# Top-32 selection in an attention and expert kernel: whole rows against paired row halves

### What does this kernel compute?

```python
scores = scale * np.matmul(q, k.transpose(0, 1, 3, 2))
kth = np.partition(scores, -top_k, axis=-1)[..., -top_k:-top_k + 1]
mask = scores >= kth
scores = np.where(mask, scores, -1000000000.0)
scores = scores - np.max(scores, axis=-1, keepdims=True)
attn = np.exp(scores)
attn = attn / (np.sum(attn, axis=-1, keepdims=True) + 1e-09)
return np.matmul(attn, v).astype(np.float32)
...
        for s in range(S):
            fresh_e = int(np.argmax(logits[b, s]))
            if s == 0 or local_gate[b, s] < 0.5:
                e = fresh_e
            else:
                e = prev_e if prev_e >= 0 else fresh_e
            prev_e = e
            ...
            h = np.maximum(x[b, s] @ w1[e], 0.0)
            out[b, s] = p[e] * (h @ w2[e])
```

### What was edited?

Each row of 576 scores is taken as two halves of 288. VectorE forms the larger of each pair (`larger_halves`); GpSimd forms the smaller as the integer sum of both bit patterns less the larger's (`smaller_halves`). The 32 largest of the larger half and the 16 largest of the smaller half are selected, with four and two rounds. The 32nd largest of the row is then the largest of 17 pairwise minima (`merge`, `threshold`). One instruction makes the edges of a whole group. The sum is issued on GpSimd two groups ahead, behind the subtractions. The arrays of the late expert routing move from a work buffer and buffers of their own into `s_sb`.

```diff
-CHAIN = GROUP * (2 * ROUNDS - 1)
+UPPER = ROUNDS
+LOWER = ROUNDS // 2
+TOPS = TOPK + 1 + TOPK // 2
+CHAIN = GROUP * (2 * UPPER - 1 + 2 * LOWER - 1)
...
+            def best(g, j, low, rnd):
+                at = low * (TOPK + 1) + 8 * rnd
+                dve.max(top[:, g % 2, j, at:at + 8], half_at(g, j, low, rnd)).then_inc(chain, 1)
...
+            def larger_halves(g):
+
+                a, b = halves_at(g)
+                hold(dve, evac, BIAS + GROUP * (g + 1))
+                dve.tensor_tensor(pair[:, 0, :, :], a, b, ALU.max).then_inc(upper_done, GROUP)
+
+            def merge(g, j0=0, j1=GROUP, done=0):
+
+                a = top[:, g % 2, j0:j1, TOPK // 2 - 1:TOPK]
+                step, n = a.ap[-1]
+                a = bass.AP(a.tensor, a.offset + step * (n - 1), [*a.ap[:-1], [-step, n]])
+                hold(dve, chain, CHAIN * g + (done or CHAIN))
+                dve.tensor_tensor(cuts[:, j0:j1, :], a, top[:, g % 2, j0:j1, TOPK:TOPS], ALU.min).then_inc(cuts_done, 1)
+
+            def threshold(g, j0=0, j1=GROUP):
...
+                dve.tensor_reduce(kth[:, g % 2, j0:j1], cuts[:, j0:j1, :], AX.X, ALU.max).then_inc(kth_done, 1)
+
+            def first_best(g):
...
+                    best(g, j, 0, 0)
+                    if g > 0 and j == 0:
+                        merge(g - 1)
+                    if g > 0 and j == 1:
+                        threshold(g - 1)
...
+                    first_best(g)
...
+                    behind(g, 18)
+                    for j in range(GROUP):
+                        strike(g, j, 0, 2)
+                    larger_halves(g + 1)
+                    behind(g, 21)
+                    for j in range(GROUP):
+                        best(g, j, 1, 1)
+                    behind(g, 24)
+                    for j in range(GROUP):
+                        best(g, j, 0, 3)
+                    routes(3)
...
+            def smaller_halves(g):
+
+                a, b = (x.bitcast(I32) for x in halves_at(g))
+                larger, smaller = (pair[:, at, :, :].bitcast(I32) for at in (0, 2 + g % 2))
+                hold(pool, evac, BIAS + GROUP * (g + 1))
+                pool.tensor_tensor(smaller, a, b, ALU.add).then_inc(summed, 1)
+                hold(pool, summed, g + 1)
+                hold(pool, upper_done, GROUP * (g + 1))
+                pool.tensor_tensor(smaller, smaller, larger, ALU.subtract).then_inc(lower_done, 1)
...
-                    edges(0)
+                    edges(GROUP - final)
...
-                    edges(1)
                     subtract(0)
-                    if not final:
-                        edges(2)
                     subtract(1)
                     if not final:
                         subtract(2)
                     early_moves(GROUPS * (r - 2) + k)
+                    if GROUPS * r + k + 2 < TILES // GROUP:
+                        smaller_halves(GROUPS * r + k + 2)
                     if k < GROUPS - 1:
                         biases(r, k + 1)
```

More of the change, by code:

```diff
@@ L96, in build @@
         s_sb = sb("s_sb", [P, RING * S])
-        work = sb("work", [P, GROUP, S])
+        pair = sb("pair", [P, 4, GROUP, HALF])
         p_sb = sb("p_sb", [P, GROUP * SP_])
@@ L100, in build @@
         oT_sb = sb("oT_sb", [P, GROUP * P])
-        top = sb("top", [P, 2, GROUP, ROUNDS, 8])
+        top = sb("top", [P, 2, GROUP, TOPS])
+        cuts = sb("cuts", [P, GROUP, TOPK // 2 + 1])
+        kth = sb("kth", [P, 2, GROUP])
         nmax = sb("nmax", [P, 2, GROUP])
@@ L143, in build, with late_at @@
         tok_sb = sb("tok_sb", [P, 3, COLS])
[L144 to L150, removed]
+        late_bf = s_sb[:, :].bitcast(BF16)
+        def late_at(at, n):
+            return late_bf[:, at * COLS:(at + n) * COLS].rearrange("p (c n) -> p c n", c=COLS)
+        lane_of = late_at(0, P)
+        at_tile = late_at(P, NTA)
+        token_marks = late_at(P + NTA, 2 * NTA)
+        gate_marks = late_at(P + 3 * NTA, 3 * NTA)
+        gate_bits = late_bf[:, (P + 6 * NTA) * COLS:(P + 6 * NTA + 3) * COLS].rearrange("p (n c) -> p n c", n=3)
+        gate_rest = s_sb[:, (P + 6 * NTA + 4) * COLS // 2:(P + 6 * NTA + 6) * COLS // 2]
+        passed = s_sb[0:1, (P + 6 * NTA + 6) * COLS // 2:(P + 6 * NTA + 6) * COLS // 2 + 32 * E].rearrange(
+            "p (t e) -> p t e", e=E)
         tiles = sb("tiles", [P, E])
@@ L153, in build @@
         below_it = sb("below_it", [P, E])
-        passed = sb("passed", [1, 32, E])
         expert_of = sb("expert_of", [1, 32])
@@ L181, in p_at, with halves_at @@
             return p_sb[:, slot * SP_:(slot + 1) * SP_]
+        def halves_at(g):
+            at = GROUP * g % RING
+            both = s_sb[:, at * S:(at + GROUP) * S].rearrange("p (g h n) -> p g h n", g=GROUP, h=2)
+            return both[:, :, 0, :], both[:, :, 1, :]
         lane_row = small_sb[:, 0:P]
@@ L207, in build @@
         chain = sem("chain")
+        upper_done = sem("upper_done")
+        summed = sem("summed")
+        lower_done = sem("lower_done")
+        cuts_done = sem("cuts_done")
+        kth_done = sem("kth_done")
         nmax_done = sem("nmax_done")
@@ L785, in below @@
                 t = 2 * TPU * r + n
-                act.wait_ge(edge_done, BIAS + t + 1)
+                act.wait_ge(edge_done, GROUPS * r + k + 1)
                 hold(act, turned, BIAS + t - GROUP + 1)
@@ L989, in _ @@
             dve.memset(ones[:, :], 1.0)
+            dve.memset(top[:, :, :, TOPK:TOPK + 1], -NEG)
             dve.memset(lg_all[:, :], 0.0).then_inc(zeroed, 1)
@@ L996, in reciprocals, with half_at @@
                 dve.reciprocal(rinv[:, par, :], psum_eps[:, par, :]).then_inc(rinv_done, 1)
[L998 to L1004, removed]
+            def half_at(g, j, low, rnd):
+                return pair[:, 2 + g % 2 if low else min(rnd, 1), j, :]
+            def best(g, j, low, rnd):
+                at = low * (TOPK + 1) + 8 * rnd
+                dve.max(top[:, g % 2, j, at:at + 8], half_at(g, j, low, rnd)).then_inc(chain, 1)
@@ new lines, in strike, with behind @@
+            def strike(g, j, low, rnd):
+                at = low * (TOPK + 1) + 8 * rnd
+                dve.match_replace(half_at(g, j, low, rnd + 1), top[:, g % 2, j, at:at + 8], half_at(g, j, low, rnd),
+                                  NEG).then_inc(chain, 1)
+            def behind(g, n):
+                hold(dve, chain, CHAIN * g + n)
+            def larger_halves(g):
+                a, b = halves_at(g)
+                hold(dve, evac, BIAS + GROUP * (g + 1))
+                dve.tensor_tensor(pair[:, 0, :, :], a, b, ALU.max).then_inc(upper_done, GROUP)
@@ new lines, in merge @@
+            def merge(g, j0=0, j1=GROUP, done=0):
[5 more added lines that the diff above has]
+            def threshold(g, j0=0, j1=GROUP):
+                hold(dve, cuts_done, g + 1 + j0 // (GROUP - 1))
+                if g > 1:
+                    hold(dve, edge_done, g - 1)
+                dve.tensor_reduce(kth[:, g % 2, j0:j1], cuts[:, j0:j1, :], AX.X, ALU.max).then_inc(kth_done, 1)
@@ L1006, in largest @@
+            def first_best(g):
+                if g > 1:
+                    hold(dve, nmax_done, g - 1)
+                for j in range(GROUP):
+                    hold(dve, upper_done, GROUP * g + (j + 1 if g == 0 else GROUP))
+                    best(g, j, 0, 0)
[3 more added lines that the diff above has]
+                        threshold(g - 1)
             def largest(r, first):
                 for k in range(GROUPS):
-                    if isinstance(r, int) and GROUPS * r + k == TILES // GROUP - 1:
+                    g = GROUPS * r + k
+                    if g == TILES // GROUP - 1:
@@ L1010, in largest @@
                         break
[L1011 to L1034, removed]
@@ L1035, in largest, with routes @@
+                    def routes(rnd):
+                        if rnd == 1 and g > 1:
+                            reciprocals(g - 2, k % 2)
                         if routed(r) is not None:
                             early_routes(routed(r), k, rnd)
+                    if g == 0:
+                        a, b = halves_at(0)
+                        for j in range(GROUP):
+                            dve.wait_ge(evac, BIAS + j + 1)
+                            dve.tensor_tensor(pair[:, 0, j, :], a[:, j, :], b[:, j, :], ALU.max).then_inc(upper_done, 1)
@@ new lines, in largest @@
+                    first_best(g)
+                    behind(g, 2)
+                    strike(g, 0, 0, 0)
+                    strike(g, 1, 0, 0)
+                    behind(g, 3)
+                    strike(g, 2, 0, 0)
+                    behind(g, 5)
+                    best(g, 0, 0, 1)
+                    best(g, 1, 0, 1)
+                    behind(g, 6)
+                    best(g, 2, 0, 1)
+                    routes(0)
+                    behind(g, 8)
+                    strike(g, 0, 0, 1)
@@ new lines, in largest @@
+                    strike(g, 1, 0, 1)
```

(93 more changed lines are left out.)

### Where does the old version spend its time?

The page is one execution under the profiler, slowest core; times in us unless marked ns, Lnnn a source line. Parts: engine busy times, 40 slices in busy tenths (PEclk is TensorE's granted clock), DMA queues, the critical chain, the costliest instruction groups (busy, mean ns, idle before and its releaser), DMA issues.

```text
span 940.3 us, 16056 instructions
## 1 busy us (share of the span) xinstructions
PE 776.7 (83%) x4434; PEld 418.5 (45%) x4435; DVE 759.8 (81%) x1668; ACT 515.7 (55%) x1074; POOL 332.7 (35%) x553
## 2 busy tenths in 40 slices
PE   3677657766699989876998998679998889999995
PEld 1344435444444444444444444444444444444442
DVE  7999999999999999999999999999999441111100
ACT  3666666656577777665777677576776401111110
POOL 1343433424343543434353534254453221010111
PEclk7666586767699999976999999879999999999998
DMA  3091101021208777842287769215779562854820
GB/s 127 17 394 38 40 14 53 1 67 37 75 10 325 290 312 293 305 167 76 96 326 306 287 233 362 107 60 194 273 298 347 227 258 90 328 222 194 328 80 24
DMA packets 23456, 171.13 MB, mean 182 GB/s; under 512 B 5259, under 2 KB 6539, under 8 KB 15184
## 3 DMA queue, kind: packets, MB, share of 16 engines
q10 hardware_dynamic: 6624, 96.47, 26.0%
q1 hardware_dynamic: 12912, 62.43, 17.8%
q0 software_dynamic: 3840, 11.28, 3.2%
HBM read 160.73 MB, written 10.75 MB: 182 GB/s over the span
## 4 chain that ended last, share of the span: by engine, by line
DVE 39%; issue 29%; PE 27%; ACT 2%; DMA 1%; POOL 1%; DVEq 0%; ACTq 0%; POOLq 0%
DVE top L1025 21%; DVE work L1033 14%; PE ps L706 8%; PE ps L711 8%; PE ps L562 2%; PE ps L553 2%; PE ps L427 2%; PE ps L456 1%; PE ps L417 1%; PE ps L696 1%; ACT p_sb L795 1%; DVE rinv L996 1%; PE ps L688 1%; POOL p_sb L1367 1%; ACT pT_sb L803 1%
## 5 line engine op out<-in xcount | busy, mean ns | idle before, releaser
L1025 DVE MAX8 top<-work 128x8 f32<-128x576 f32 x423 | 293.0, 753 | 0.9 <-DVE gates L1121 0.5
L427 PE MATMUL ps<-id_sb,p_sb 128*128 128x128 f32 x720 | 130.5, 322 | 120.1 <-ACT p_sb L795 120.1
L1367 POOL TENSOR_TENSOR p_sb<-s_sb,p_sb 128x576 f32<-128x576 f32 x143 | 202.2, 1414 | 64.9 <-ACT p_sb L788 45.6
L1033 DVE MATCH_REPLACE8 work<-top,work 128x576 f32<-128x576 f32 x282 | 207.3, 750 | 0.0
L427 PEld LDWEIGHTS ps<-id_sb,p_sb 128*128 128x128 f32 x720 | 93.9, 164 | 170.6 <-issue 169.5
L788 ACT ACTIVATE p_sb<-s_sb,edge 128x576 f32<-128x576 f32 x143 | 108.3, 770 | 78.0 <-POOL edge L1362 77.5
L1362 POOL TENSOR_SCALAR edge<-top 128x1 f32<-128x1 f32 x143 | 30.6, 214 | 332.5 <-DVE top L1025 322.5
L803 ACT ACTIVATE pT_sb<-ps 128x640 f32<-128x640 f32 x144 | 101.1, 702 | 84.8 <-PE ps L427 81.3
L417 PE MATMUL ps<-qk_sb 64*128 64x288 f32 (+1 forms) x640 | 128.6, 534 | 5.8 <-DMA qk_sb<-in_qk 4.1
L1258 DVE TENSOR_SCALAR moe<-ps 128x512 f32<-128x512 f32 x22 | 15.2, 692 | 137.9 <-PE ps L706 137.9
L456 PE MATMUL ps<-pT_sb,v_sb 128*64 128x64 f32 (+5 forms) x1152 | 112.9, 354 | 12.1 <-ACT pT_sb L803 12.1
(11 more groups left out here) (150 smaller groups left out, 680.2 us busy)
## 6 DMA issues: line engine op xcount, KB each, us to landing
w_sb<-in_w ACTq DMA_DIRECT2D x46, 2048.0 KB, 11.1
w_sb<-in_w SPq DMA_DIRECT2D x18, 2048.0 KB, 12.7
qk_sb<-in_qk SPq DMA_DIRECT2D x15, 864.0 KB, 4.9
v_sb<-in_v SPq DMA_DIRECT2D x16, 320.0 KB, 3.4
x_dram<-w_sb SPq DMA_DIRECT2D x3, 1024.0 KB, 4.8
qk_sb<-in_qk SPq DMA_DIRECT2D x2, 432.0 KB, 3.5
x_dram<-w_sb SPq DMA_DIRECT2D x1, 768.0 KB, 9.8
x_dram<-w_sb SPq DMA_DIRECT2D x6, 64.0 KB, 4.9
```

Source lines behind the costliest of these rows:

```text
L427: mm = pe.transpose(ps[:, bank + c // 4, (c % 4) * P:(c % 4 + 1) * P], p_at(n % GROUP)[:, c * P:(c + 1) * P], id_sb[:, :])
L1025: dve.max(top[:, par, j, rnd, :], src).then_inc(chain, 1)
L1033: dve.match_replace(work[:, j, :], top[:, par, j, rnd, :], src, NEG).then_inc(chain, 1)
L1367: pool.tensor_tensor(p_at(j)[:, 0:S], s_at((GROUP * k + j) % RING), p_at(j)[:, 0:S], ALU.subtract).then_inc(added, 1)
```

### How fast was the old version?

| | us |
|---|---|
| median of three runs | 945.18 |
| span of the profiled execution | 940.3 |
| TensorE matmul busy | 776.7 (83%) |
| VectorE busy | 759.8 (81%) |
| ScalarE busy | 515.7 (55%) |
| GpSimd busy | 332.7 (35%) |
| VectorE busy between 130 and 700 us | 567.7 of 570 |
| TensorE busy between 130 and 250 us, granted clock 0.72 | 78.8 of 120 |
| TensorE busy between 250 and 400 us, granted clock 0.96 | 137.9 of 150 |
| VectorE busy between 720 and 940 us | 48.4 of 220 |

### What was expected?

It took VectorE to bound the attention stage, with GpSimd's passes taking back much of some 57 us. Savings of 15 us early, 0.1 us in each of 31 later groups and some 2 us in the last gave 928 us, range 898 to 960.

### Did it help?

New time over old: 1.0065, so slower.

The changed kernel took 950.36 us (median of five runs, 949.52 to 952.12) against 945.18 us (943.37 to 946.4) before: a ratio of 1.0065, 95% interval 1.0048 to 1.0082. The change made the kernel slower by 5 us. The profiled executions span 948.6 us after and 940.3 us before. In every run with both figures the span is 1.7 to 2.1 us shorter than the time, so the profiled execution of the kernel before, whose 940.3 us are its span and not its time, was some 3 us faster than its median, and that of the changed kernel was its median run. Sums taken from the two profiles therefore overstate the loss by about 3 us.

What follows compares the result with a forecast made beforehand.

Steps and rivals of the forecast that it cites:

- The savings that it named: Attention stage: 0.9 us in each of 16 early groups, 15 us; 0.1 us in each of 31 later; some 2 us in the last.
- The price of the halved instructions: VectorE in the attention stage: one maximum falls from 0.69 to 0.39 us, one replace from 0.74 to 0.44 us.
- GpSimd's pass: GpSimd in the attention stage: each of two new passes of 864 elements takes an estimated 2.1 us.
- a two-input instruction of VectorE waits for a GpSimd instruction under way: Attention stage: it seems to wait for GpSimd's end, so maximum, sum, difference and merge run one after another.
- The early groups: First 16 attention groups: VectorE sets them at 14.0 us with the wait for the sum's end, 0.9 us saved each.
- The groups with expert work: Later 31 attention groups, expert work mixed in: 14.0 to 15.4 us, in the mean 0.1 us saved each.
- a loop of 15.2 us: Attention groups with expert work: 9.5 us from edge to last copied scores, less 0.3, plus 1.0 + 2.1 + 2.1 and 0.8.
- a group before of nearly 15 us: Kernel before, VectorE per group of three tiles: 12 maxima of 0.69 us and 9 replaces of 0.74 us.
- The tail: Behind the attention stage: stays as before, no change in time.
- GpSimd's passes and the held merge: Attention loop: two passes of 2.1 us each, run in series between VectorE's maximum and merge, take back much of the saving.
- The strongest rival: Later attention groups: loop takes 15.4 us throughout, busy TensorE delays it, 31 x 0.8 us lost against 15, 955 us; slower 0.32.
- The saving of the last group: Last attention group: some 2 us shorter.

### Why was the prediction wrong?

The prediction was 928 us, faster; measured were 950.36 us, slower by 0.65%. The time lies inside the range of 898 to 960 us, the direction was wrong. The savings that it named, 15, 3 and 2 us, add up to 20 us, which gives 925 and not 928 us.

*The price of the halved instructions: right.* 0.39 and 0.44 us were forecast, the profile has 0.39 and 0.43. So was GpSimd's pass, 2.1 us forecast, 2.0 measured, and that a two-input instruction of VectorE waits for a GpSimd instruction under way: with both passes the merge, an instruction of 0.19 us on the selected values, lasted 1.80 us, and written as a reduction with one input it took 0.24 us in the mean in a kernel that keeps the passes.

*The early groups: right in kind, the size too small.* 0.9 us per group was forecast, from nearly 15 to 14.0. An edge is GpSimd's first instruction on a group's threshold, and the first 13 intervals between the edges of consecutive groups went from 14.56 to 13.50 us, 13.8 us in all. Both levels had been taken about 0.4 us too high, since busy shares were added up; and VectorE did not wait for the end of GpSimd's integer sum in every group: seven of the 13 took 13.3 us, the others 13.6 to 13.9.

*The groups with expert work: this step failed.* These are the groups, 23 of the intervals between edges, in which TensorE and ScalarE also do early expert tiles. The prediction took the later groups to vary from 14.0 to 15.4 us and set their mean 0.1 us below before. It took the distance from edge to copied scores from one group and closed a loop over it, and it let long and short groups average out. In the kernel before they did so only because VectorE needed the next scores late. There, in the groups in which they fell behind, ScalarE and TensorE mostly took 15.0 to 16.0 us for their part while VectorE went on at 14.5; the lag from the edge to the copy of the attention output grew from 2.4 us to as much as 7.4, and they caught up during the routing. The changed kernel asks for the next group's scores to make the pairs while six maxima of the present group are still to come, 8.4 us after an edge and not 15.5. The lag then stays near 2 us and long groups are paid in full: 15.27 us per group against 14.54, 16.8 us over 23 groups.

The comparison had a second fault. It set a loop of 15.2 us beside a group before of nearly 15 us, a sum of busy shares; measured from edge to edge, an undisturbed group before takes 14.52 us. Against that, 15.2 us is a loss of 0.7 us in every such group.

The early demand for the next group's scores is the main cause of the slowdown. Put into the kernel before as a mere wait, 4.3 us ahead of the group's end, it cost 9.0 us (952.49 against 943.45), and 6.4 us ahead of it 9.6 us (953.06). The latter wait alone lengthened the 23 groups by 11.3 us. Of the changed kernel's 16.8 us, some 3 more are a single group in which the expert matmuls began at TensorE's lower clock level (17.50 us against 14.52). With the smaller halves made on VectorE, moving the pair instructions behind the last maxima took the kernel from 958.09 to 945.32 us.

*Terms put at nothing.* The start up to the first edge took 2.2 us more, and the ten intervals around the routing 4.3 us more; the prediction had no term of its own for either. The tail was to stay; in the profile it was 2.5 us longer, which nothing ties to the change.

*GpSimd's passes and the held merge: a smaller part than the prediction gave them.* With the integer difference left out the kernel took 946.06 us, with the merge as a one-input reduction 945.14 us: either alone takes away 4 to 5 us by the medians, and no run has both, so the two are not to be added. But without the difference the 23 groups with expert work still took 345.9 us, and with both passes gone 345.3 us, about the 345.8 us of the kernel before with the wait alone. Taking both passes away and giving VectorE the minimum did not help as a whole (958.09 us): VectorE's own 1.05 us per group is a likely reason, as the early groups took 5.7 us and the routing groups 5.0 us more than in the changed kernel, while the early demand stayed.

*The strongest rival was near the truth in size.* The prediction's sentence on a slower kernel named 15.4 us throughout in the later groups, 0.8 us lost in each, and 955 us; it put this on the loop over GpSimd, delayed by a busy TensorE, and the runs put it on the early demand first. The saving of the last group was right (2.4 us against 2).

What stays open: the ten intervals around the routing lost 4.3 us, and the kernels tried range from 168.3 to 176.8 us there. They mix VectorE's own work, small two-input instructions held by GpSimd and lag paid back; no run takes these apart. A kernel with late pairs and with the smaller halves on GpSimd was not tried, so how much of the 13.8 us saved in the early groups can be kept is not known. There is one profile of each kernel, so it is not known how often the expert work begins at the lower clock.

### What carries over to other kernels?

Where engines hand work on through a ring, ask not only whether the mean pace of each fits, but how far one may fall behind before another waits. A change that needs the next stage's data earlier spends that lead, and in uneven stretches it shows as the longest engine's time in every step; an added wait in the old kernel prices it before anything is rebuilt. And when taking one wait away moves time into the wait one line further on, as 26.5 of 28.2 us did here when a held instruction was freed, the wait that was taken away was not the bound.

### What did the runs show of the hardware?

VectorE and GpSimd hold each other off in both directions. GpSimd's sum, 2.01 us alone, took 2.90 when VectorE's pairwise maximum of 1.06 us had begun 0.05 us before it; the maximum took 2.01 us when the sum had begun 0.92 us earlier. The selecting maxima and replaces, with one input, were not held: in the changed kernel 713 maxima overlapped a GpSimd pass of over 1 us and lasted 443 ns in the mean, the 151 others 450 ns; the replaces took 443 ns either way. The Trainium skill, page "SBUF — State Buffer", section "SBUF: two separate sides", calls the shared pair of ports "an exclusive lock, not a bandwidth split", taken for the whole instruction by whichever starts first; the durations here agree.

An integer pass of 864 elements took GpSimd 2.0 us and a floating-point one of 864 took VectorE 1.05 us, a ratio of 1.9. The Trainium skill, page "GPSIMD Engine Reference", section "Elementwise — side-by-side cycle accounting", has 1.96 for a floating-point addition of 2048 elements; this case's trace is close to it.
